# Token weights transposed by VectorE, the first batch's low-rank steps ahead of a flag, gates loaded in longer runs

### Which function is being tuned?

```python
f = 1.0 / (1.0 + np.exp(-f_logit))              # gated linear attention
for t in range(S):
    state = f[:, :, t, :, None] * state + np.einsum('bhd,bhe->bhde', k[:, :, t], v[:, :, t])
    y[:, :, t] = np.einsum('bhd,bhde->bhe', q[:, :, t], state)
xt = x.transpose(0, 2, 1)                       # low-rank token mixing (rank 32), then an MLP
u = x + (xt @ U @ V).transpose(0, 2, 1)
x = u + np.maximum(u @ w_ch1, 0.0) @ w_ch2
theta = x @ w_theta                             # second mixing layer
zr, zi = x * np.cos(theta), x * np.sin(theta)
u = x + einsum('ts,bsd->btd', w_tok_r, zr) + einsum('ts,bsd->btd', w_tok_i, zi)
return u + np.maximum(u @ w_ch, 0.0)
```

### What was edited?

W_tok_r and W_tok_i are loaded by 48 DMAs that put each 32 by 32 block at its transposed place (runs of 128 B); a VectorE transpose within 32 by 32 blocks finishes the job in place, 12 instructions of 128 by 768. High and low parts are then made from SBUF, 768 columns at a time. The W_tok_r loads no longer wait for the last tail. These steps (`th`, `wt`, `wh`) move under "dn" of the first half and "up" of the second half of the last batch; X, H, S, Z move between the last nine "dn" steps; `FRONT` is empty, and W_tok_i's later high and low parts are made during the first mixing steps. To allow this, SBUF tiles of the second stage are laid out anew and zh, zl, wth split in two tiles. The first lead is issued ahead of the flag (and repeated on the general path), with the third gate sum and halves of the w1 low parts between its steps; the other halves follow the first three "up" steps. The gates lie as 96 rows of 12 KB; each gate sum gets a second reduction. GpSimd clears pads and splits w2 ahead of the flag.

```diff
-RT = 8
-RP = S // RT
+
+RT = 64
+RP = H * S // RT
 C = S // P
+RC = H * C
...
-GATE_EXP = {("A", 4): [1], ("y", 4): [2, 3]}
-GATE_SUM = {("y", 4): [1], ("A", 5): [2], ("y", 5): [3]}
+GATE_EXP = {("A", 4): [1], ("y", 4): [2], ("y", 5): [3]}
+GATE_SUM = {("y", 4): [1], ("A", 5): [2]}
...
+FIRST_LEAD = [("h", 0), ("w1", 0), ("h", 1), ("sum", 3), ("w1", 1), ("v", 0), ("v", 1), ("most", 0), ("t", 0), ("v", 2),
+              ("w1", 2), ("t", 1), ("t", 2)]
+W1_LATER = {("up", 0, n): n for n in range(3)}
...
-W_MIX = [[("w", _w, _k, _half) for _k in range(C) for _half in range(2)] for _w in range(2)]
-W_INDEX = {s: n for n, s in enumerate(W_MIX[0] + W_MIX[1])}
-W_BANKS = [[5, 6, 7], [0, 1, 4, 5, 6, 7]]
-
-FRONT_UNDER = W_MIX[0][0:4] + [("X", 0), ("X", 1)] + W_MIX[0][4:6] + [("H", 0)] + W_MIX[0][6:8]
-FRONT_UNDER += [("X", 2)] + W_MIX[0][8:10] + [("H", 1)] + W_MIX[0][10:12] + [("S", 0)]
-FRONT = W_MIX[1][0:4] + [("S", 1), ("H", 2)] + W_MIX[1][4:7] + [("Z", 0)] + W_MIX[1][7:10]
-FRONT += [("Z", 1)] + W_MIX[1][10:12] + [("S", 2)]
+W_UNDER = [("th", 0)]
+W_UNDER += [("wt", 0, k) for k in range(C)] + [("wh", 0, k) for k in range(C)] + [("wt", 1, k) for k in range(C)]
+
+FRONT_AT = [[], [("X", 0)], [("X", 1)], [("H", 0), ("wh", 1, 0)], [("H", 1), ("S", 0)], [("X", 2)], [("Z", 0), ("S", 1)],
+            [("H", 2)], []]
+FRONT_UNDER = [s for steps in FRONT_AT for s in steps]
+FRONT = []
+EARLY = 3
...
+        under = [x for n, s in enumerate(DN[1]) for x in [s] + FRONT_AT[n]]
+        return [(0, s) for s in UP0 + spread(DN[0] + UP1, W_UNDER, PE_NS) + under]
...
+            if begins and k == 0:
+                out += ahead("X") + [("wh", 1, 1), ("Z", 1), ("S", 2)] + mix[0:4] + ahead("H") + [("wh", 1, 2)]
+                out += mix[4:5] + ahead("Z", k + AHEAD - 1) + ahead("S") + mix[5:6]
+                continue
...
-                sp.dma_start(gate_raw[a - 1][:, :, :], f_logit[a].rearrange("h (p t) d -> p h (t d)", p=RP)
+                sp.dma_start(gate_raw[a - 1][:, :], f_logit[a].rearrange("h (g t) d -> (h g) (t d)", t=RT)
...
-            sp.wait_ge(dve_r, r_done(B - 1, TAIL[-1]))
-            sp.dma_start(tok_raw[0][:, :, :], w_tok_r.rearrange("(k p) n -> p k n", p=P)).then_inc(s_tok[0], 16)
-            sp.dma_start(tok_raw[1][:, :, :], w_tok_i.rearrange("(k p) n -> p k n", p=P)).then_inc(s_tok[1], 16)
-            sp.dma_start(theta_raw[:, :, :], w_theta.rearrange("(k p) n -> p k n", p=P)).then_inc(s_theta, 16)
+            for n, src in enumerate((w_tok_r, w_tok_i)):
+                for kk in range(C):
+                    for i in range(4):
+                        cols = slice(kk * P + 32 * i, kk * P + 32 * i + 32)
+                        sp.dma_start(tok_raw[n][32 * i:32 * i + 32, kk, :].rearrange("r (j c) -> r j c", c=32),
+                                     src[:, cols].rearrange("(j r) c -> r j c", r=32)).then_inc(s_tok[n], 16)
+                if n == 0:
+                    sp.wait_ge(dve_r, r_done(B - 1, TAIL[-1]))
+                    sp.dma_start(theta_raw[:, :, :], w_theta.rearrange("(k p) n -> p k n", p=P)
...
+            sp.wait_ge(pe_m, UPS_DONE)
             for kk in range(C):
                 sp.wait_ge(s_x2[kk], 16)
                 load_x2(0, kk)
...
+                elif step[0] == "wh":
+                    _, w, k = step
+                    if (w, k) == (1, 1):
+                        act.wait_ge(pe_m, NM * B)
+                    act.wait_ge(dve_wt, C * w + k + 1)
+                    act.activation(wth(w, k), tok_raw[w][:, k, :], ACT.Copy).then_inc(act_tw, 1)
...
+            def gate_most(a):
+
+                sums = gate_raw[a - 1][0:RC, 0:D]
+                dve.tensor_reduce(sums, ring_m[a - 1][0:RC, 0:DM].rearrange("p (t d) -> p d t", d=D), AX.X, ALU.add
+                                  ).then_inc(dve_sums, 1)
+                dve.wait_ge(dve_sums, a)
+                dve.tensor_reduce(most[:, a - 1:a], sums, AX.X, ALU.max).then_inc(dve_most, 1)
...
+                if kind == "wt":
+                    dve.wait_ge(s_tok[w], 16 * 4 * C)
+                    dve.transpose(tok_raw[w][:, k, :], tok_raw[w][:, k, :]).then_inc(dve_wt, 1)
+                else:
+                    dve.wait_ge(act_tw, C * w + k + 1)
+                    dve.tensor_tensor(wtl[w][:, k, :], tok_raw[w][:, k, :], wth(w, k).bitcast(FP32), ALU.subtract
+                                      ).then_inc(dve_w, 1)
...
+            for step in FIRST_LEAD:
+                if step[0] == "w1":
+                    w1_low(step[1], 0)
+                elif step[0] == "sum":
+                    dve.wait_ge(pe_sum, 3)
+                    gate_most(3)
+                    dve.wait_ge(dve_most, B - 1)
+                    dve.tensor_reduce(most1[:, :], most[:, :], AX.X, ALU.max).then_inc(dve_most, 1)
+                elif step[0] == "most":
+                    dve.wait_ge(pe_most, 1)
+                    dve.tensor_reduce(most_row[:, :], ring_m[0][0:1, 0:RC + P], AX.X, ALU.max).then_inc(dve_most, 1)
+                    dve.wait_ge(dve_most, B + 1)
+                    dve.tensor_scalar(general[:, :], most_row[:, :], SAFE_DECAY, None, ALU.is_gt).then_inc(dve_flag, 1)
+                else:
+                    lead(0, step)
...
-            pe.wait_ge(dve_m, NM * B + M_FREE)
-
             for step in FRONT:
                 second_pe(0, step, 0)
-            pe.wait_ge(dve_w, len(W_INDEX))
             for b in range(B - 1):
-                for step in second(False):
+                for step in second(False, b == 0):
                     second_pe(b, step, 1)
```

More of the change, by code:

```diff
@@ L193, in later, with second @@
     return not isinstance(batch, int) or batch > 0
-def second(last):
+def second(last, begins=False):
     out = []
@@ L300, in program @@
             with ExitStack() as raw:
-                gate_raw = [sb(f"gate_raw{n}", [RP, H, RT * D], FP32, raw) for n in range(1, B)]
-                gate_exp = [sb(f"gate_exp{n}", [RP, H, RT * D], BF16, raw) for n in range(1, B)]
+                gate_raw = [sb(f"gate_raw{n}", [RP, RT * D], FP32, raw) for n in range(1, B)]
+                gate_exp = [sb(f"gate_exp{n}", [RP, RT * D], BF16, raw) for n in range(1, B)]
             with ExitStack() as gen:
@@ L315, in program @@
         with two:
[L316 to L319, removed]
+            xa = sb("xa", [P, C, DM], FP32, two)
+            xth = sb("xth", [P, NXS, KD, P], F32R, two)
+            xtl = sb("xtl", [P, NXS, KD, P], F32R, two)
+            turn = sb("turn", [P, DM], FP32, two)
+            angle = sb("angle", [P, NXS, DM], FP32, two)
+            fold = sb("fold", [P, DM], FP32, two)
@@ L322, in program @@
+            sincos = [sb(f"sincos{n}", [P, 2, DM], FP32, two) for n in range(2)]
+            zf = sb("zf", [P, NXS, 2, DM], FP32, two)
+            wth1_first = sb("wth1_first", [P, S], F32R, two)
+            wth1_rest = sb("wth1_rest", [P, C - 1, S], F32R, two)
+            zh_late = sb("zh_late", [P, C - EARLY, 2, DM], F32R, two)
+            zl_late = sb("zl_late", [P, C - EARLY, 2, DM], F32R, two)
+            out_t = sb("out_t", [P, NXS, DM], FP32, two)
             with ExitStack() as raw:
@@ L323, in program @@
                 tok_raw = [sb(f"tok_raw{n}", [P, C, S], FP32, raw) for n in range(2)]
+            wtl = [sb(f"wtl{n}", [P, C, S], F32R, two) for n in range(2)]
+            wth0 = sb("wth0", [P, C, S], F32R, two)
+            thh = sb("thh", [P, KD, DM], F32R, two)
+            with ExitStack() as raw:
                 theta_raw = sb("theta_raw", [P, KD, DM], FP32, raw)
-            zh = sb("zh", [P, C, 2, DM], F32R, two)
-            zl = sb("zl", [P, C, 2, DM], F32R, two)
-            turn = sb("turn", [P, DM], FP32, two)
@@ L338, in program @@
[L338 to L342, removed]
+            thl = sb("thl", [P, KD, DM], F32R, two)
+            gap = sb("gap", [P, DM], FP32, two)
+            xr = sb("xr", [P, C, DM], FP32, two)
+            with ExitStack() as raw:
+                ch_raw = sb("ch_raw", [P, KD, DM], FP32, raw)
@@ L343, in program, with wth @@
+            chl = sb("chl", [P, KD, DM], F32R, two)
+            gap2 = sb("gap2", [P, DM], FP32, two)
+            zh_early = sb("zh_early", [P, EARLY, 2, DM], F32R, two)
+            zl_early = sb("zl_early", [P, EARLY, 2, DM], F32R, two)
+            chh = sb("chh", [P, KD, DM], F32R, two)
             u2th = sb("u2th", [P, NXS, KD, P], F32R, two)
             u2tl = sb("u2tl", [P, NXS, KD, P], F32R, two)
+        def wth(w, k):
+            if w == 0:
+                return wth0[:, k, :]
+            return wth1_rest[:, k - 1, :] if k else wth1_first[:, :]
@@ L417, in program @@
         s_theta, s_ch = sem("theta_loaded"), sem("ch_loaded")
-        pe_w, act_tw, dve_w = (sem(n) for n in ("pe_tok_transposed", "act_tok_hi", "dve_tok_lo"))
+        dve_wt, act_tw, dve_w = (sem(n) for n in ("dve_tok_transposed", "act_tok_hi", "dve_tok_lo"))
         act_theta, dve_theta, act_ch, dve_ch = (sem(n) for n in (
@@ L431, in program @@
```

(168 more changed lines are left out.)

88 lines of the change are left out of this document (35 added, 53 removed).

### Where does the old version spend its time?

One profiled execution on the slowest core, in us unless ns is written; L12 is line 12 of the kernel. 1 busy time (PEld: TensorE's weight loads), 2 busy tenths in 40 slices (PEclk: granted clock), 3 DMA queues, 4 the chain that ended last, 5 costly groups with the idle time before them and its releaser, 6 DMA issues.

```text
span 741.1 us, 13343 instructions
## 1 busy us (share of the span) xinstructions
PE 697.0 (94%) x5418; PEld 666.6 (90%) x5418; DVE 416.2 (56%) x694; ACT 299.2 (40%) x482; POOL 129.0 (17%) x121
## 2 busy tenths in 40 slices
PE   4785999889999999999999999979999999999998
PEld 3663889879999989999989999969999999999998
DVE  5885568583665864567743403564464465456325
ACT  5772374542455534445621303372333332333211
POOL 1008900000000000000000000035433442443430
PEclk9996899899999999999999999999999999999999
DMA  6797445435304445223100640030013104003001
GB/s 138 162 222 236 63 67 78 67 53 77 55 2 76 68 57 87 38 39 67 26 2 33 231 151 3 18 132 22 22 44 118 33 9 151 22 12 113 17 1 64
DMA packets 181726, 53.20 MB, mean 72 GB/s; under 512 B 163760, under 2 KB 179120, under 8 KB 181664
## 3 DMA queue, kind: packets, MB, share of 16 engines
q1 hardware_dynamic: 177632, 45.26, 29.0%
q10 hardware_dynamic: 3456, 4.72, 1.8%
q0 software_dynamic: 576, 2.36, 0.9%
HBM read 42.86 MB, written 9.44 MB: 71 GB/s over the span
## 4 chain that ended last, share of the span: by engine, by line
PE 69%; DVE 16%; ACT 8%; issue 3%; DMA 2%; POOL 1%; SPq 1%; ACTq 0%; POOLq 0%; DVEq 0%
PE bank L1149 17%; PE bank L1151 17%; PE bank L1150 17%; PE ring_both L1193 3%; DVE qkd L909 2%; DVE qkd L915 2%; PE ring_both L1333 2%; DMA gate_raw<-in_f_logit_dram 2%; DVE hl L982 2%; PE ring_both L1149 2%; PE ring_both L1151 2%; PE ring_both L1150 2%; DVE qkd L899 2%; ACT L702 2%; DVE gains L889 1%
## 5 line engine op out<-in xcount | busy, mean ns | idle before, releaser
L669 POOL TENSOR_TENSOR zf<-xa,sincos 128x384 f32<-128x384 f32 x48 | 49.2, 1048 | 506.8 <-PE bank L1151 396.8
L1149 PE MATMUL bank<-uth,w1h 128*128 128x384 f32 x288 | 101.6, 353 | 2.0 <-DVE utl L970 1.3
L1149 PE MATMUL bank<-w2h,hh 128*128 128x384 f32 x288 | 100.1, 347 | 0.0
L1149 PE MATMUL bank<-zh,wth 128*128 128x384 f32 x288 | 100.0, 347 | 0.0
L1150 PE MATMUL bank<-utl,w1h 128*128 128x384 f32 x288 | 99.1, 344 | 0.0
L1151 PE MATMUL bank<-uth,w1l 128*128 128x384 f32 x288 | 98.8, 343 | 0.0
L1150 PE MATMUL bank<-w2l,hh 128*128 128x384 f32 x288 | 97.1, 337 | 0.0
L1151 PE MATMUL bank<-w2h,hl 128*128 128x384 f32 x288 | 97.1, 337 | 0.0
L1151 PE MATMUL bank<-zh,wtl 128*128 128x384 f32 x288 | 97.0, 337 | 0.0
L1150 PE MATMUL bank<-zl,wth 128*128 128x384 f32 x288 | 96.7, 336 | 0.0
L745 ACT ACTIVATE hh<-bank 128x384 fp32r<-128x384 f32 x96 | 46.2, 488 | 117.3 <-PE bank L1151 114.4
(11 more groups left out here) (141 smaller groups left out, 1270.4 us busy)
## 6 DMA issues: line engine op xcount, KB each, us to landing
v_in<-in_v_dram SPq DMA_DIRECT2D x24, 192.0 KB, 3.0
x_spill<-u_tile ACTq DMA_DIRECT2D x24, 192.0 KB, 2.3
xa<-x_spill SPq DMA_DIRECT2D x24, 192.0 KB, 3.4
xr<-x_spill SPq DMA_DIRECT2D x24, 192.0 KB, 3.2
out_dram<-out_t SPq DMA_DIRECT2D x24, 192.0 KB, 2.0
gate_raw<-in_f_logit_dram SPq DMA_DIRECT2D x3, 1152.0 KB, 9.1
w_raw<-in_moe_w_ch_dram SPq DMA_DIRECT2D x3, 768.0 KB, 15.7
f_blk<-in_f_logit_dram SPq DMA_DIRECT2D x72, 32.0 KB, 2.1
```

What stands on the lines that cost most here:

```text
L669: ins = pool.tensor_tensor(zf[:, k % 2, i, :], xa[:, k % C, :], sincos[k % 2][:, i, :], ALU.mult)
L1149: pe.matmul(out_ap, wh, xh, start=start, stop=False)
```

### How long did it take before?

| | us |
|---|---|
| median of 3 runs (lowest to highest) | 739.44 (737.55 to 742.14) |
| the profiled execution, its time | 742.8 |
| the profiled execution, its span | 741.1 |
| TensorE matmul busy (PE) | 697.0 (94%) |
| TensorE weight load busy (PEld) | 666.6 (90%) |
| VectorE busy (DVE) | 416.2 (56%) |
| ScalarE busy (ACT) | 299.2 (40%) |
| GpSimd busy (POOL) | 129.0 (17%) |

### Did it help?

Change in run time: -1.4%.

The kernel after takes 728.84 us (median of 4 runs, 728.23 to 731.28) against 739.46 us before: ratio 0.986, 95% interval 0.982 to 0.990. It is 10.6 us faster; 15 us had been forecast. Its profiled execution has a span of 726.4 us at a mean granted TensorE clock of 0.988. (The profiled execution of before, 742.8 us at 0.977, is one of its slower runs, so the two traces differ by 14.7 us, more than the medians.)

A forecast was written before the change was run, and what follows sets the result against it. The prediction took TensorE (94% busy) to bound the kernel almost everywhere: 739.4 - 12.5 (W_tok and front) - 2.5 (start) = about 724.5 us, with 718 to 733 us in 8 of 10 cases.

The forecast's parts named there:

- first sum: W_tok work and front before the second stage: 10 + 4.8 - 2, given as about 12.5 us saved.
- Transposes off TensorE: Before the second stage: 72 W_tok transposes leave TensorE at 0.14 us each, about 10 us saved.
- Idle time of the front: Front between 484 and 502 us: 4.8 us of TensorE idle time gained, 2 us of it coming back.
- The earlier lead: Kernel start: x copied first, so the first lead starts earlier; 2.5 us counted as saved.
- a lead 5 us earlier: Kernel start: first lead begins at about 58.5 us instead of 63.59 us, 5 us earlier.
- a chain to the first "up" 2 us longer: From first lead to first "up", 11.8 us before: gate sum, reductions and w1 halves in between cost about 2 us.
- The guess that loads for the next attention may take some of it: After the early first lead: loads for the next attention may take some of the gain, so 2.5 us is counted.
- The feared stall: Last "up" steps: late W_tok loads hold VectorE and ScalarE, TensorE stalls some 20 us, about 745 us; slower: 0.04.

The follow-up runs named there:

- second comparison: Changed kernel and kernel before with the W_tok part alone, both against before on one chip: 728.40 us and 729.86 us, before 739.71 us.
- the first experiments: Kernel before with the start part alone, 739.07 us, and with the W_tok part alone, 730.86 us, each beside before at 741.17 us.

### Why the prediction came out as it did

The main cause of the 10.6 us is the work on W_tok before the second stage (called the W_tok part below: the loads in transposed blocks, VectorE's transposes in place of TensorE's, X, H, S and Z under the last "dn" steps, no front). With that part alone the kernel took 730.9 us against 741.2 (ratio 0.9865), and 729.9 against 739.7 in a second comparison. The start part is the rest: the first lead ahead of the flag, the gates in 12 KB rows, the w1 halves and GpSimd's order. The forecast, 12.5 us for W_tok and 2.5 us for the start, had the direction, the mechanism and the larger part right; the term that was mis-sized most is the transposes, and the nearness of two others is luck, as said below. (The terms of its first sum, 10 + 4.8 - 2, make 12.8 and not 12.5.)

**Transposes off TensorE, forecast 10 us, measured 7.6 us.** The forecast took the 0.140 us that a weight load lasts as the step from one transpose to the next ("at about that step"), and that failed: loads overlap the matmuls beside them. With 72 transposes put back that nobody reads, the kernel took 736.2 us, and TensorE needed 110.4 us instead of 102.8 us from the last lead to the first mixing matmul, 0.106 us each. The trace of before could have told: its 18 transposes in a row last 2.13 us from the first start to the last end and one lasts 0.27 us, so they follow one another every 0.109 us ((2.13 - 0.27) / 17).

```profile
492.28 2.13 PE L1312 MATMUL bank<-ident,tok_raw 128*128 128x128 f32 x18
```

The Trainium skill ("TensorE: Matmul & The Clock Gate", section "Architectural detail: the array is 16× 32×32, not 1× 128×128") says that TensorE can pull weight loads ahead of matmuls that are still under way. The trace agrees: with the transposes put back, the first load of a group of four and the MLP matmul ahead of it begin at the same time, 425.46 us. TensorE had no gap there: it was busy 50 of 50 us between 420 and 470 us in that run, so the whole 7.6 us went into the time (736.2 us against 728.4 and 728.8).

**Idle time of the front, forecast 4.8 us less 2 us, measured 6.0 us less 3 us.** The forecast took TensorE's 4.8 us of idle time in the front as gained and 2 us of it as coming back. The other 6.0 us by which the stretch from the last lead to the first mixing matmul became shorter (116.4 us with the start part alone, 110.4 us with the transposes put back but without the emptying of PSUM behind them) are what is left when the transposes are taken off: waits around them, and matmuls at a lower granted clock (before, between 484 and 502 us, TensorE was idle 4.8 us and the clock 0.92; with the start part alone 4.4 us and 0.81). Whether moving X, H, S and Z without the rest would have removed them was not tried. The mixing then gave 3 us back: from its first matmul to the end it takes 241.0 us before and 244.2 after (243.9 with the W_tok part alone). That the net, 2.8 us forecast, comes so near to 2.9 us is luck: both terms were about 1 us too small. Of the 3 us, 2.1 to 2.2 us is one wait that every kernel with the W_tok part shows: the theta product of the fifth chunk waits for the low part of its transposed input. After, in order of time:

```profile
490.68 0.56 DVE L1100 SCALAR_TENSOR_TENSOR angle<-turn,angle 128x384 f32<-128x384 f32 x1
491.27 1.89 DVE L1103 TENSOR_SCALAR angle<-angle 128x384 f32<-128x384 f32 x1
493.08 0.94 DVE L1066 TENSOR_TENSOR wtl<-tok_raw,wth_rest 128x768 fp32r<-128x768 f32 x1
...
495.31 0.56 DVE L1082 TENSOR_TENSOR xtl<-ring_both,xth 128x384 fp32r<-128x384 f32 x1 [1.28 <-ACT xth L831]
495.92 0.66 PE L1221 MATMUL ring_both<-thh,xth 128*128 128x384 f32 x1 [2.20 <-DVE xtl L1082]
```

Ahead of it an angle step takes 1.89 us in place of 0.36, and ScalarE's copy of the transposed input stands in order behind the sines that need that angle. So part of what leaving the front gained came back as a wait one stage later. Another 0.5 to 0.6 us is a wait of TensorE for VectorE's `xr` (after: at 529.55 us) that shows in every kernel with the W_tok part and neither before nor with the start part alone. None of this was tested by a run.

**The earlier lead, forecast 2.5 us, measured 1.5 to 2.1 us, unresolved.** The forecast counted a lead 5 us earlier, a chain to the first "up" 2 us longer, and half a microsecond lost to the loads of the next attention. The lead came 5.7 us earlier, its chain became 0.8 us shorter (11.0 us in place of 11.8), and of the 6.5 us by which the first "up" was early most was lost. That 2.5 us lies near the 1.5 to 2.1 us is therefore luck: two errors of the sum cancel. The start part alone gave 739.1 us beside 741.2, ratio 0.9977 (0.9948 to 1.0006); added to the W_tok part it gave 728.4 us beside 729.9. The guess that loads for the next attention may take some of it was right in kind and too small, and it missed another taker. Two takers stand in the traces, and the clock decides how much of the rest is seen. First, the w1 halves moved under the first "up" steps (1.29, 1.42 and 0.95 us on VectorE) stand ahead of the tail's steps, and TensorE waits for these. After, VectorE:

```profile
73.20 1.29 DVE L1131 TENSOR_TENSOR w1l<-w_raw,w1h 128x768 fp32r<-128x768 f32 x1
74.42 0.54 DVE L1027 TENSOR_TENSOR u_tile<-ring_both,x_tile 128x384 f32<-128x384 f32 x1
74.88 0.54 DVE L1041 SCALAR_TENSOR_TENSOR hl<-bank,hh 128x384 fp32r<-128x384 f32 x1
75.35 1.42 DVE L1131 TENSOR_TENSOR w1l<-w_raw,w1h 128x768 fp32r<-128x768 f32 x1
76.69 0.70 DVE L931 STREAM_TRANSPOSE gains<-f_blk 128x512 f32<-128x512 f32 x1
77.32 0.52 DVE L1027 TENSOR_TENSOR u_tile<-ring_both,x_tile 128x384 f32<-128x384 f32 x1
```

After, TensorE (in brackets what it waited, 2.8 us in all; before shows 0.4 us at these places):

```profile
77.89 0.44 PE L1339 MATMUL ring_both<-h,vw 96*128 96x384 f32 x1 [1.55 <-DVE u_tile L1027]
81.17 0.55 PE L1343 MATMUL ring_both<-ident,u_tile 128*128 128x128 f32 x3 [1.25 <-DVE utl L1029]
```

Second, the attention of the next batch did not move with the lead. Its third set of block loads was issued from 116.95 us on, against 115.87 before, so TensorE reached the fourth chunk's scores early and waited 4.6 us for them instead of the 2.7 us of before; they came at 136.15 us against 138.15.

The clock is the third thing. During that wait the granted clock falls, and it stays at 0.50, its lower level of 1.2 GHz, until about 141 us. But this is not the early start's doing: before shows the same fall behind its wait of 2.7 us, and the W_tok part alone shows it in one of two profiles behind the same wait. The granted clock is the column behind GpSimd's busy time. After, before, and with the W_tok part alone, whose first "up" came 6.3 us later than after's:

```profile
130.00:150.00 20.00, 15.19 (x163) 14.27 (x158) 14.98 (x22) 11.03 (x19) 0.00 (x0) 0.83 0.44 56
...
130.00:150.00 20.00, 17.13 (x144) 16.22 (x143) 12.59 (x19) 11.57 (x19) 0.00 (x0) 0.83 0.46 66
...
130.00:150.00 20.00, 17.08 (x210) 16.03 (x208) 15.58 (x23) 13.18 (x22) 0.00 (x0) 1.00 0.42 59
```

ScalarE's first and seventeenth copy of hh mark the progress of the first MLP. After:

```profile
72.21 0.49 ACT L786 ACTIVATE hh<-bank 128x384 fp32r<-128x384 f32 x1 [3.99 <-PE bank L1223]
...
144.83 0.47 ACT L786 ACTIVATE hh<-bank 128x384 fp32r<-128x384 f32 x1
```

With the W_tok part alone:

```profile
78.55 0.49 ACT L774 ACTIVATE hh<-bank 128x384 fp32r<-128x384 f32 x1 [4.00 <-PE bank L1187]
...
144.22 0.47 ACT L774 ACTIVATE hh<-bank 128x384 fp32r<-128x384 f32 x1
```

Before, the seventeenth copy:

```profile
147.29 0.47 ACT L745 ACTIVATE hh<-bank 128x384 fp32r<-128x384 f32 x1
```

So of a lead of 6.3 to 6.5 us at the first copy 2.5 us are left at the seventeenth against before, and none against that profile of the W_tok part alone; its second profile, with a mean clock of 0.91 between 130 and 150 us, has that copy at 146.47 us, 1.6 us behind after. In all, the five profiles with the early start have it at 144.1 to 145.5 us, the three without at 144.2 to 147.3. The last lead begins at 379.4 to 381.6 us in the five and at 379.1 to 383.6 us in the three. What the start part is worth is thus within what the clock does to single runs. Each share was read from traces; leaving out half of the block loads brought the scores forward by 1.2 us only, and the w1 halves were not tried apart.

**The sum.** 7.6 + 6.0 - 3.1 = 10.5 us for W_tok and 1.5 to 2.1 us for the start make 12.0 to 12.6 us; the medians show 10.6 us and, in the second comparison, 11.3 us (739.7 to 728.4), so these terms, most of them from single profiles, are about 1 us too high together. At 728.8 us the time lies within the range that was given; the largest part of the 4.3 us to the forecast of 724.5 us is the price of the 72 transposes, 2.4 us too high. The feared stall (W_tok loads that come late and hold up VectorE and TensorE) did not come: the W_tok loads were issued by 427.5 us, and VectorE's transposes of the second matrix, from 449.0 us on, waited for none of them.

### What carries over to other kernels?

Price what leaves a busy TensorE by the step that it adds to the stream, not by the length of its weight load; read that step from a row of several in the trace, or put the bare instructions back to measure it. Time gained ahead of a stage whose other engines run in order was kept here only until the first operand that did not move with it; list such operands (loads, VectorE steps put in front, chains through two engines) before the gain is counted. And where the granted clock differs from run to run, look at it before a small difference is called work, but do not expect runs of equal mean clock to settle 1 us: at 0.988 after took 727.4 to 729.9 us.

### What did the runs show of the hardware?

The scatter of this kernel follows the granted clock: the 19 runs of before beside the first experiments go from 737.49 us at a mean clock of 0.988 to 745.26 us at 0.975. One fall lies where TensorE was waiting: after, the clock is 1.00 until 134 us, 0.54 from there to 136 us, within the 4.6 us wait, and 0.50 (1.2 GHz) behind it, where the scores took 2.08 us in place of the 1.16 us that they take at the full clock. The length of the wait alone does not tell whether it falls: behind a wait of 2.7 us at the same place it fell before, and with the W_tok part alone it stayed at 1.00 in one profile and the scores took 1.16 us.

VectorE and GpSimd were slow at the same time: the angle step of 0.36 us (360 ns median of 24) took 1.89 us and ended 0.2 us after this GpSimd subtraction, which took 2.22 us instead of 1.84.

```profile
490.72 2.22 POOL L716 TENSOR_TENSOR zl_early<-zf,zh_early 128x768 fp32r<-128x768 f32 x1 [0.95 <-ACT zh_early L824]
```

The Trainium skill ("SBUF — State Buffer", section "SBUF: two separate sides") says that GpSimd and a VectorE instruction that uses both ports, or reads two inputs from SBUF, take turns on a shared pair of SBUF ports, each holding it for a whole instruction. These rows fit that; that the angle step is such an instruction no run shows, nor did one take either of the two away.

A load that puts blocks of 32 by 32 at transposed places, in 128 B runs, cost SyncE 17.5 us of issue for 24 DMAs of 96 KB (410.0 to 427.5 us, 0.73 us each), while TensorE stayed busy.
